# Expert tiles of a routed MLP: the order of row requests, gathers and the last write wait

### What does this kernel compute?

```python
# x: (2304, 512); w1: (8, 512, 1024); w2: (8, 1024, 512)
logits = x @ w_gate
noisy = logits + np.log1p(np.exp(x @ w_noise)) * noise
top2 = np.argpartition(-noisy, 2, axis=1)[:, :2]
top2_l = np.take_along_axis(noisy, top2, axis=1)
top2_l = top2_l - top2_l.max(-1, keepdims=True)
top2_w = np.exp(top2_l)
top2_w /= top2_w.sum(-1, keepdims=True) + 1e-09
out = np.zeros((N, D), dtype=np.float32)
for e in range(E):
    for k in range(2):
        mask = top2[:, k] == e
        if not mask.any():
            continue
        h = np.maximum(x[mask] @ w1[e], 0.0)
        out[mask] += top2_w[mask, k, None] * (h @ w2[e])
```

### What does the change do?

ScalarE requests the rows of tile j + 3 after it has moved and split h of tile j; before, it requested those of tile j + 2 ahead of that. GpSimd copies the row numbers of tile j to yrow and reads the table of settled writes before it scatters tile j - 1, and gathers behind that scatter. The wait for the last writes is taken from GpSimd to SyncE. In tile 2, TensorE places the product that spreads the routing columns in the middle of the down product and not after a quarter of it.

```diff
--- before.py
+++ after.py
@@ -573,6 +573,11 @@
                 end = sp.value_load(ends[0:1, e - 2:e - 1], min_val=1, max_val=SLOTS + 1)
                 sp.wait_ge(down_done, end)
                 load_expert(e)
+            for i in range(2):
+                at = SLOTS + (SLOTS + 1 - i) % 2
+                written = sp.value_load(settled[0:1, at:at + 1], min_val=SURE // 2 * 16, max_val=SLOTS * 16)
+                sp.wait_ge(y_scattered[i], written)
+                sp.sem_inc(wait_passed, 1)
 
         @block.gpsimd
         def _(pool):
@@ -723,24 +728,34 @@
 
             last_row = pool.to_reg(N - 1)
 
-            def gather_part(j, par):
-
-                after(pool, y_done, j - 1)
+            def prepare_rows(j, par):
+
                 after(pool, y_scattered[par], half_of(j) * 16)
                 pool.wait_ge(meta_taken, j + 1)
+                pool.tensor_copy(yrow[par][:], rows[:, bass.ds(j, 1)]).then_inc(yrow_set, 1)
+
+            def writes_before(j):
+
+                return pool.value_load(settled[0:1, bass.ds(j, 1)], min_val=16, max_val=SLOTS * 16)
+
+            def gather_rows(j, par, earlier):
+
+                after(pool, y_done, j - 1)
                 if isinstance(j, int) and j == EARLY0:
                     for i in range(2):
                         pool.wait_ge(y_scattered[i], (EARLY0 + 1 - i) // 2 * 16)
-                if not (isinstance(j, int) and j < EARLY):
-                    earlier = pool.value_load(settled[0:1, bass.ds(j, 1)], min_val=16, max_val=SLOTS * 16)
+                if earlier is not None:
                     pool.wait_ge(y_scattered[1 - par], earlier)
                     pool.sem_inc(wait_passed, 1)
-                pool.tensor_copy(yrow[par][:], rows[:, bass.ds(j, 1)]).then_inc(yrow_set, 1)
                 pool.wait_ge(yrow_set, j + 1)
                 pool.sem_inc(wait_passed, 1)
                 pool.indirect_dma_start(out=part[par][:], out_offset=None, in_=out,
                                         in_offset=bass.IndirectOffsetOnAxis(ap=yrow[par][:], axis=0),
                                         bounds_check=last_row, oob_is_err=False).then_inc(part_gathered[par], 16)
+
+            def gather_part(j, par):
+                prepare_rows(j, par)
+                gather_rows(j, par, None)
 
             def scatter_y(j, par):
                 pool.wait_ge(y_done, j + 1)
@@ -750,9 +765,10 @@
                                         bounds_check=last_row, oob_is_err=False).then_inc(y_scattered[par], 16)
 
             def slot_tile(j, par):
-                gather_part(j, par)
-                scatter_y(j, par)
-
+                earlier = writes_before(j)
+                prepare_rows(j, par)
+                scatter_y(j - 1, 1 - par)
+                gather_rows(j, par, earlier)
 
             pool.wait_ge(part_zero, 2)
             pool.wait_ge(out_zeroed, ZEROED)
@@ -766,26 +782,24 @@
             gather_part(3, 1)
             gather_part(4, 0)
             scatter_y(3, 1)
-            scatter_y(4, 0)
             pool.wait_ge(routed, 1)
             with pool.Fori(2, SURE // 2 - 1) as i:
                 slot_tile(i * 2 + 1, 1)
                 slot_tile(i * 2 + 2, 0)
 
             tiles1 = used_tiles(pool)
-            for j in range(SURE - 1, SLOTS):
+            slot_tile(SURE - 1, (SURE - 1) % 2)
+            for j in range(SURE, SLOTS + 1):
                 par = j % 2
-                if j < SURE:
-                    gather_part(j, par)
-                    scatter_y(j, par)
-                else:
-                    with pool.If(tiles1 > j + 1):
-                        gather_part(j, par)
-                        scatter_y(j, par)
-            for i in range(2):
-                written = pool.value_load(settled[0:1, SLOTS + (SLOTS + 1 - i) % 2:SLOTS + (SLOTS + 1 - i) % 2 + 1], min_val=SURE // 2 * 16, max_val=SLOTS * 16)
-                pool.wait_ge(y_scattered[i], written)
-                pool.sem_inc(wait_passed, 1)
+                with pool.If(tiles1 > j):
+                    if j < SLOTS:
+                        earlier = writes_before(j)
+                        with pool.If(tiles1 > j + 1):
+                            prepare_rows(j, par)
+                    scatter_y(j - 1, 1 - par)
+                    if j < SLOTS:
+                        with pool.If(tiles1 > j + 1):
+                            gather_rows(j, par, earlier)
 
         @block.scalar
         def _(act):
@@ -918,10 +932,10 @@
 
             def slot_tile(j, par):
                 high_of_x(j + 1, 1 - par)
-                act.wait_ge(meta_taken, j + 1)
-                load_x(j + 2, par)
                 move_h(j, par)
                 high_of_h(j, par)
+                act.wait_ge(meta_taken, j + 2)
+                load_x(j + 3, 1 - par)
             def mlp(g, first):
                 if g < 2:
                     split_x(g, range(DC))
@@ -991,6 +1005,8 @@
             act.wait_ge(meta_taken, 4)
             load_x(5, 1)
             high_of_h(3, 1)
+            act.wait_ge(meta_taken, 5)
+            load_x(6, 0)
             slot_tile(4, 0)
             with act.Fori(2, SURE // 2 - 1) as i:
                 slot_tile(i * 2 + 1, 1)
@@ -1001,10 +1017,6 @@
                 if j + 1 < SLOTS:
                     with act.If(tiles1 > j + 2):
                         high_of_x(j + 1, (j + 1) % 2)
-                if j + 2 < SLOTS:
-                    with act.If(tiles1 > j + 3):
-                        act.wait_ge(meta_taken, j + 1)
-                        load_x(j + 2, j % 2)
                 if j < SURE:
                     move_h(j, j % 2)
                     high_of_h(j, j % 2)
@@ -1012,6 +1024,10 @@
                     with act.If(tiles1 > j + 1):
                         move_h(j, j % 2)
                         high_of_h(j, j % 2)
+                if j + 3 < SLOTS:
+                    with act.If(tiles1 > j + 4):
+                        act.wait_ge(meta_taken, j + 2)
+                        load_x(j + 3, (j + 3) % 2)
 
         @block.vector
         def _(dve):
@@ -1618,9 +1634,9 @@
                 after(pe, y_done, j - 1)
                 pe.wait_ge(he_low, j + 1)
                 if isinstance(j, int) and j == 2:
-                    down_part(j, par, e, range(2))
+                    down_part(j, par, e, range(HC // 2))
                     spread_columns()
-                    down_part(j, par, e, range(2, HC))
+                    down_part(j, par, e, range(HC // 2, HC))
                 else:
                     down_part(j, par, e, range(HC))
 
```

### Where does the old version spend its time?

How to read it: one execution, slowest core, us unless ns; L and a number is a source line. 1 busy time by engine, 2 the same in 40 slices (tenths; PEclk the granted TensorE clock), 3 DMA queues, 4 the chain that set the end, 5 groups by cost and what they waited for, 6 DMA issues and landing times.

```text
span 1014.1 us, 19798 instructions
## 1 busy us (share of the span) xinstructions
PE 981.6 (97%) x5432; PEld 843.5 (83%) x5433; DVE 552.8 (55%) x1326; ACT 442.4 (44%) x1088; POOL 479.7 (47%) x560
## 2 busy tenths in 40 slices
PE   7999899999999999999999999999999999999993
PEld 6889799798998998999988778877888888787872
DVE  4677522425225234234255877666766776767672
ACT  5899733334243342342244433443344344434440
POOL 4666577756786787787727221111221221122121
PEclk9999999999999999999999999999999999999998
DMA  7999577959999999998615852889695948678221
GB/s 173 221 220 219 118 231 251 293 169 335 303 303 312 325 318 323 312 297 288 203 42 170 297 153 72 253 271 281 186 280 146 279 154 272 179 240 240 53 63 40
DMA packets 257487, 225.25 MB, mean 222 GB/s; under 512 B 84620, under 2 KB 189068, under 8 KB 257424
## 3 DMA queue, kind: packets, MB, share of 16 engines
q1 hardware_dynamic: 219344, 185.02, 61.6%
q0 software_dynamic: 9280, 28.62, 8.1%
q10 hardware_dynamic: 28800, 10.83, 4.7%
HBM read 140.68 MB, written 85.82 MB: 223 GB/s over the span
## 4 chain that ended last, share of the span: by engine, by line
PE 68%; DMA 7%; DVE 6%; ACT 6%; issue 6%; ACTq 3%; DVEq 1%; SPq 1%; POOL 1%; POOLq 0%
PE bank L1492 20%; PE bank L1509 20%; PE bank L1594 10%; PE bank L1586 9%; DMA part<-out,yrow 4%; ACT hq L908 3%; PE bank L1424 2%; ACTq L891 2%; DMA out<-y_sb,yrow 2%; ACT he L917 2%; PE bank L1408 2%; PE bank L1446 1%; PE bank L1534 1%; DVE hT L1204 1%; PE bank L1432 1%
## 5 line engine op out<-in xcount | busy, mean ns | idle before, releaser
L1594 PE MATMUL bank<-W,he 128*128 (+1 forms) x960 | 229.3, 394 | 5.4 <-DVE he L1212 5.0
L1586 PE MATMUL bank<-W,xe 128*128 (+1 forms) x960 | 225.0, 390 | 0.0
L1594 PEld LDWEIGHTS bank<-W,he 128*128 128x128 f32 x960 | 179.0, 188 | 49.9 <-issue 10.9
L1509 PE MATMUL bank<-W,gs 128*128 128x512 f32 x864 | 217.8, 396 | 0.0
L1586 PEld LDWEIGHTS bank<-W,xe 128*128 128x128 f32 x960 | 180.1, 188 | 38.0
L1492 PE MATMUL bank<-xs,W 128*128 128x384 f32 x832 | 202.0, 340 | 3.6 <-DVE xs L1089 1.7
L1509 PEld LDWEIGHTS bank<-W,gs 128*128 128x128 f32 x864 | 161.3, 188 | 31.0 <-DVE gs L1094 0.5
L748 POOL DMA_INDIRECT out<-y_sb,yrow x40 | 40.8, 1019 | 267.0 <-DVE y_sb L1220 259.9
L908 ACT ACTIVATE hq<-bank 32x256 f32<-32x256 f32 x320 | 119.7, 374 | 106.2 <-issue 95.8
L1492 PEld LDWEIGHTS bank<-xs,W 128*128 128x128 f32 x832 | 148.6, 188 | 11.7 <-issue 3.1
L648 POOL TENSOR_TENSOR raw<-raw,xT 128x512 fp32r<-128x512 f32 x112 | 145.0, 1295 | 9.0
(11 more groups left out here) (180 smaller groups left out, 1005.3 us busy)
## 6 DMA issues: line engine op xcount, KB each, us to landing
W<-split_weights SPq DMA_DIRECT2D x112, 512.0 KB
raw<-moe_w SPq DMA_DIRECT2D x128, 256.0 KB, 3.7
split_weights<-xT SPq DMA_DIRECT2D x112, 256.0 KB, 4.1
split_weights<-raw SPq DMA_DIRECT2D x112, 256.0 KB, 4.1
xg<-x_by_expert ACTq DMA_DIRECT2D x160, 64.0 KB
v_pairs<-v SPq DMA_DIRECT2D x16, 544.0 KB, 4.2
q_raw<-q SPq DMA_DIRECT2D x16, 288.0 KB, 3.6
out<-zeros SPq DMA_DIRECT2D x12, 384.0 KB, 4.5
```

The lines of the kernel that those rows point to most:

```text
L1509: ins = nc.tensor.matmul(y_ps[t][:], gs[c % 2][:, gl, t * P:(t + 1) * P], w_out_s[:, wl, c], start=(c == 0 and gl + wl == 0), stop=(c == F ...
L1586: ins = nc.tensor.matmul(h2_ps[par][:, f * 512:(f + 1) * 512], xe[par][:, xl, d * P:(d + 1) * P], weights(e, wl, d * FE + f * 512), start= ...
L1594: ins = nc.tensor.matmul(ye_ps[par][:], he[par][:, hl, c * P:(c + 1) * P], weights(e, wl, W1COLS + c * DM), start=(c == 0 and wl + hl == 0 ...
```

### How long did it take before?

| | us |
|---|---|
| median of 3 runs | 1017.32 (1017.27 to 1018.94) |
| profiled execution, its own time | 1015.75 |
| its span in the profile | 1014.1 |
| TensorE matmul busy | 981.6 (97%) |
| VectorE busy | 552.8 (55%) |
| ScalarE busy | 442.4 (44%) |
| GpSimd busy | 479.7 (47%) |

### Faster or slower?

Change in run time: -0.72%.

| | before | after |
|---|---|---|
| median of 10 runs each, us | 1018.13 | 1011.52 |
| range of the runs, us | 1014.69 to 1023.83 | 1008.16 to 1013.57 |
| span of the profiled execution, us | 1014.1 | 1006.5 |

The ratio is 0.9928 with a 95% interval of 0.9904 to 0.9952. On the 1017.32 us of the three runs before, that is 1010.0 us, 0.8 us under the lower end of the stated range. The kernel became faster by 0.7%, nearly twice the 0.4% that was forecast. The changed kernel was measured twice more, each time beside the kernel before: 0.9931 (0.9910 to 0.9951) and 0.9940 (0.9917 to 0.9962).

A forecast was written before the change was run, and what follows sets the result against it. It took TensorE to bound the expert stage. Gains of 3.2 us from waits, 0.4 us from the later column product and 0.3 us at the end sum to 3.9 us: 1017.3 becomes 1013.4 us, range 1010.8 to 1016.8 us.

The forecast's parts named there:

- the tile stage: Over 34 tile periods of the expert stage, 3.2 us of about 5.5 us of late he or y_sb would go.
- the write's own landing: At the program's end, most of the 9.5 us after the last scatter's issue is this landing and stays.
- the moved wait: At the program's end, 0.3 us would go from the 9.5 us after the last scatter's issue.
- GpSimd's earlier preparation in the tiles: Before a gather, 0.82 us and the copy go; helps at expert changes, where VectorE waits for part; no separate gain.
- The column product: TensorE's later column product was to give 0.4 us.
- The other side: Late requests delay xe, gathers meet weight traffic: 1 us goes, 1 us returns, about 1017.3 us; within 0.2% has chance 0.25.

### Why was the prediction right in direction and too small?

The change took 0.7% off the time, where 0.4% was forecast. In the profiles the span fell by 7.6 us: 3.7 us in the tile stage, 2.6 us behind the last scatter's issue, 0.7 us between the last down product (the product with w2) and that issue, and 0.6 us ahead of the compared tiles, which is within what traces of one kernel differ there. **The main cause of the gain is the tile stage, as forecast:** with ScalarE's requests moved behind its h work alone, the time fell to 0.9956 (0.9939 to 0.9974) of the kernel before. **The main cause of the extra is the end of the program.** The closing instruction of GpSimd, a DRAIN, takes 6.44 us, and it stood behind GpSimd's wait for the last write. With the wait on SyncE it runs while the write lands. Moving only this wait in the kernel before took the time to 0.9964 (0.9946 to 0.9983) and the stretch from the last scatter's issue to the end from 10.48 to 8.06 us; putting only this wait back in the changed kernel made that stretch 11.67 us instead of 7.87, with a write that landed 1.2 us later than in the kernel before.

**The step that failed.** The prediction saw 9.5 us between the end of the last scatter's issue and the end of the program and took most of it for the write's own landing, which no reordering could shorten; it gave the moved wait 0.3 us. The landing was less than a third: GpSimd saw the write 2.8 us after the end of its issue, and 6.45 us of DRAIN followed. The term measured 2.6 us. The lines of the program's own block would have told them apart: they list sequencer instructions, which the busy times and the timeline leave out. Without them the 9.5 us had no instruction to their name, and a stretch without a name was taken for a transfer.

**A term that was missing.** Before the change, the last tile's sum waited for its gather, not for its product: it began 1.97 us after the last product ended, and the chain of waits called this "issue". Copying the row numbers ahead brought it to 1.24 us, a gain of 0.72 us at the very end, which the prediction had counted only for changes of expert. With GpSimd's part of the change alone, the sum began 7.09 us after the start of the last product and not 7.85. With the last tile's gather put ahead of the scatter it began 0.03 us after the product's end, so the rest was the gather too.

**The tile stage was right in mechanism.** The prediction said that the row requests held up ScalarE's part of h by about 2.7 us and VectorE by 1.4 us in each tile, and that putting them behind, with GpSimd's row numbers prepared earlier, would take 3.2 us of TensorE's waits. The 34 tiles became 3.7 us shorter, and with ScalarE's part alone the last 27 tiles already came to 296.34 us from 300.51, exactly what the whole change gives. What it did not see is why such small waits existed at all with VectorE busy 55% of the time: the loop of VectorE and ScalarE from one tile to the next was 10.92 us long, TensorE's tile 10.976 us, so that a delay of 2.1 us from a gather was hardly made up. A kernel whose requests held VectorE up for 1.8 us per tile and not 1.4 bears this out: its tiles took 11.48 us and not 11.13. After the change VectorE waits for TensorE in nearly every tile (46.2 us in 33 places), and that is the reserve which absorbs the gathers.

**GpSimd's earlier preparation in the tiles was named as a further help.** It is not an addition. Alone it brought the last 27 tiles from 300.51 to 297.98 us, but with ScalarE's part in, nothing of the waits for he was left for it. The prediction's 3.2 us covered both, so the sum did not suffer. The three parts alone give 0.36, 0.44 and 0.19%, together 0.99%, and the whole gave 0.72%; the overlap fits, though the intervals of about 0.2% each would cover part of the difference.

**The column product gained nothing.** In one of the early tiles, TensorE multiplies to spread the routing columns; the prediction gave the later place of this product 0.4 us, by a wait of 0.44 us in the one trace it had. Kernels that keep the old place show the two products around it in 11.82 us (578.62 to 590.44 us with only the wait on SyncE moved), the same as with the new place (578.86 to 590.68 us). The wait of 0.44 us is in one of the five traces with the old place, so the term measured nothing.

**The other side did not come.** The late requests were feared to hold up xe, and the gathers to meet more of the weight traffic. VectorE waited 11.0 us in all for xe over 34 tiles, and 10.5 before, and for gathered rows 2.8 us, and 5.4 before. But the fear names a real edge: the order and the lead need each other. The order without the extra tile of lead was 5.0% slower than the kernel before (VectorE waited 92.7 us for rows), and the lead without the order 1.0% slower (tiles of 11.48 us).

**What swallowed part of the gain.** The seven tiles from 602 to 681 us gained nothing. In the kernel before a late h and a late sum held TensorE there, and the third expert's weights came 0.1 us ahead of that sum; in the changed kernel TensorE waited for these weights (0.5 and 0.8 us), and in another trace of it 2.1 us, after which the granted clock fell to 0.50 for a while and the next product took 7.35 us and not 5.73. With w1 requested when its buffer's last up product was done, that wait went, the 34 tiles took 373.10 us and the time was 1006.57 us against 1010.51 us of the changed kernel beside it (0.9888 with an interval of 0.9862 to 0.9914, and 0.9940 with 0.9917 to 0.9962, of the kernel before).

### What carries over to other kernels?

Keep the last wait of a program off the engine that has the long closing instruction: on GpSimd here, a wait for a landing write put 6.44 us behind the landing instead of beside it. Where many small waits cost little each, compare the lengths of the loops, not the busy shares: an engine at 55% can have next to no reserve, and an instruction moved out of its loop buys the reserve back, but requests that move behind the work must also move a tile further ahead. And before a stretch without busy instructions is called a transfer, look which sequencer instructions lie in it.

### What did the hardware show that was not expected?

- The closing DRAIN of GpSimd took 6.44 or 6.45 us in eleven of the fourteen traces, whether it began 0.15 us behind the end of the last indirect DMA's issue (999.8 us in the changed kernel) or 4.0 us behind it, when the write had landed (with the wait put back on GpSimd). In the three others it took 6.53, 6.62 and 6.91 us. They are those in which the landing was seen latest after the DRAIN's start (3.3, 3.5 and 3.8 us), and each of these DRAINs ended 3.1 to 3.2 us after it was seen. Whether the DRAIN waits for something that follows the landing is open; no run changed the landing alone. The Trainium skill, "VectorE: DVE Perf Modes", section "The DRAIN you can't avoid", gives the DRAINs before and after a kernel as about 12 ns on all five engines. The traces agree in size for the closing DRAINs of four engines (7 to 17 ns) and not for GpSimd, and the measurement decides. What GpSimd does in that time is open; no run left its indirect DMAs out.
- The weights of the third expert, loaded by a queue of their own at a busy share of the DMA engines of 0.83 to 0.97, made the first seven tile periods of the same program 78.61, 78.59 and 80.79 us long, against 76.75 us where w1 was requested earlier: 1.8 to 4.0 us. The 27 tiles that followed repeated within 0.01 us.
- In the third of these the wait itself was 2.1 us, and about 1.6 us were the clock: after it the granted clock was 0.50 (the 1.2 GHz level) from 676 to 678 us, and the product of 24 matmuls took 7.35 us and not 5.73. The clock also fell without a wait of TensorE, at about 555 us in the kernel with w1 requested earlier (0.50 from 556 to 558 us, 24 matmuls in 7.30 us), for a reason that stays open.
